# Early expert tiles cut into four parts of eight products instead of eight parts of four

## The diff under test

CHUNKS goes from 8 to 4. In each part TensorE does eight products where it did four; the transposes and the evictions go with the part that holds them. The rule that spreads the parts over the places is the same. The last tile's first four products, formerly its part 0, become a part of their own, "lead", in the same place as before.

```diff
@@ -60,7 +60,7 @@
 SLOTS = 2
 STEPS = ROUNDS_E * 2 * GROUPS
 FROM = 4
-CHUNKS = 8
+CHUNKS = 4
 BIAS = 10
 UPPER = ROUNDS
 LOWER = ROUNDS // 2
@@ -317,7 +317,7 @@
                 parts = [("turn", TER * b)] + [(c, t) for t in range(TER * b, TER * (b + 1) - last) for c in range(CHUNKS)]
                 for n, part in enumerate(parts):
                     table.setdefault(at[n * len(at) // len(parts)], []).append(part)
-            table.setdefault((STEPS - 2, SLOTS - 1), []).append((0, LAST))
+            table.setdefault((STEPS - 2, SLOTS - 1), []).append(("lead", LAST))
             return table
 
         early_at = early_parts()
@@ -608,30 +608,27 @@
             def early_part(c, t):
                 if c == "turn":
                     early_turn_rows(t)
+                elif c == "lead":
+                    pe.wait_ge(ew1_in, 32 * (t + 1))
+                    pe.wait_ge(exT_done, t + 1)
+                    pe.wait_ge(ey_done, t)
+                    early_first(t, 0, 6, range(0, 2))
                 elif c == 0:
                     pe.wait_ge(ew1_in, 32 * (t + 1))
                     pe.wait_ge(exT_done, t + 1)
                     if t > 0:
                         pe.wait_ge(ey_done, t)
-                    early_first(t, 0, 6, range(0, 2))
+                    early_first(t, 0)
                 elif c == 1:
-                    early_first(t, 0, 6, range(2, DC))
+                    early_turn_h(t, 0)
+                    early_first(t, 1)
                 elif c == 2:
-                    early_turn_h(t, 0)
-                    early_first(t, 1, 6, range(0, 2))
-                elif c == 3:
-                    early_first(t, 1, 6, range(2, DC))
-                elif c == 4:
                     early_turn_h(t, 1)
                     pe.wait_ge(ew2_in, 32 * (t + 1))
-                    early_second(t, range(0, 2))
-                elif c == 5:
-                    early_second(t, range(2, 4))
-                elif c == 6:
+                    early_second(t, range(0, 4))
+                else:
                     pe.wait_ge(ehT_done, 2 * t + 2)
-                    early_second(t, range(4, 6))
-                else:
-                    early_second(t, range(6, FC)).then_inc(ey_ps, 1)
+                    early_second(t, range(4, FC)).then_inc(ey_ps, 1)
                     if t % TER < TER - 1:
                         early_turn_rows(t + 1)
 
@@ -901,21 +898,20 @@
 
             def early_part(c, t):
                 flat = "p f q -> p (f q)"
-                if c == 1:
+                if c == 0:
                     act.wait_ge(eh_ps, 2 * t + 1)
                     act.activation(h_sb[:, 0:512], ps[:, 6, :], ACT.Relu).then_inc(eh_done, 1)
-                elif c == 2:
+                elif c == 1:
                     act.wait_ge(ehT_ps, 2 * t + 1)
                     act.activation(hT_sb[:, 0:4, :].rearrange(flat), ps[:, 7, :], ACT.Copy).then_inc(ehT_done, 1)
-                elif c == 3:
                     act.wait_ge(eh_ps, 2 * t + 2)
                     act.activation(h_sb[:, 512:F], ps[:, 6, :], ACT.Relu).then_inc(eh_done, 1)
                     for s in range(2):
                         load_w1(act, 2 * ((t + 1) % TER) + s, w1_at(s), ew1_in)
-                elif c == 4:
+                elif c == 2:
                     act.wait_ge(ehT_ps, 2 * t + 2)
                     act.activation(hT_sb[:, 4:8, :].rearrange(flat), ps[:, 7, :], ACT.Copy).then_inc(ehT_done, 1)
-                elif c == CHUNKS - 1:
+                elif c == 3:
                     if t % TER == 0:
                         act.wait_ge(early_row_gate, t // TER + 1)
                     if t > 1:
@@ -928,7 +924,7 @@
                             load_w2(act, 2 * ((t + 1) % TER) + s, w2_at(s), ew2_in)
                     else:
                         load_w2(act, 1, DC * F, w_in)
-                if c == "turn" or c == CHUNKS - 1 and t % TER < TER - 1:
+                if c == "turn" or c == 3 and t % TER < TER - 1:
                     t = t if c == "turn" else t + 1
                     act.wait_ge(exT_ps, t + 1)
                     act.activation(xT_sb[:, t % 2, :, :].rearrange("p k q -> p (k q)"), ps[:, 7, :],
@@ -1012,7 +1008,7 @@
             normalise(r, k - 1)
             take_pT(r, GROUP * k + 2)
             take_oT(r, k)
-            early_part(1, LAST)
+            early_part(0, LAST)
             normalise(r, k)
 
 
@@ -1023,8 +1019,8 @@
             act.wait_ge(ehT_ps, 2 * LAST + 1)
             act.activation(hT_sb[:, 0:4, :].rearrange("p f q -> p (f q)"), ps[:, 7, :], ACT.Copy).then_inc(ehT_done, 1)
             exp_logits(B - 1)
-            early_part(4, LAST)
-            early_part(CHUNKS - 1, LAST)
+            early_part(2, LAST)
+            early_part(3, LAST)
 
 
             def expert(t, q, par):
@@ -1498,7 +1494,7 @@
                 for t in range(EARLY):
                     if q == early_step.get((0, t)) and 0 < t % TER < TER - 1:
                         early_gather(t + 1)
-                    if t < LAST and q == early_step[(CHUNKS - 1, t)] + 1:
+                    if t < LAST and q == early_step[(3, t)] + 1:
                         early_scatter(t)
 
             def sums(g):
```

## The computation

```python
scores = scale * np.matmul(q, k.transpose(0, 1, 3, 2))
kth = np.partition(scores, -32, axis=-1)[..., -32:-31]
scores = np.where(scores >= kth, scores, -1e9)
attn = softmax(scores)                       # eps in the sum
x = (attn @ v), heads joined: (4, 576, 512)
logits = x @ w_gate;  local = sigmoid(x @ w_local)
for b, s:
    e = argmax(logits[b, s]) if s == 0 or local[b, s] < 0.5 else prev_e
    out[b, s] = softmax(logits[b, s])[e] * (np.maximum(x[b, s] @ w1[e], 0) @ w2[e])
```

## Baseline

| what | value |
|---|---|
| median of 3 runs | 916.6 us (916.04 to 919.87) |
| the profiled execution, its own time | 917.19 us |
| its span in the profile | 915.3 us |
| TensorE busy | 758.8 us, 83% |
| VectorE busy | 707.3 us, 77% |
| ScalarE busy | 513.0 us, 56% |
| GpSimd busy | 519.6 us, 57% |
| chain that ended last, by engine | TensorE 37%, VectorE 27%, issue 22%, ScalarE 8% |

### Profiler output for the unedited kernel

How to read it: one execution, slowest core, us unless ns; L and a number is a source line. 1 busy time by engine, 2 the same in 40 slices (tenths; PEclk the granted TensorE clock), 3 DMA queues, 4 the chain that set the end, 5 groups by cost and what they waited for, 6 DMA issues and landing times.

```text
span 915.3 us, 17305 instructions
## 1 busy us (share of the span) xinstructions
PE 758.8 (83%) x4434; PEld 402.7 (44%) x4435; DVE 707.3 (77%) x2393; ACT 513.0 (56%) x1089; POOL 519.6 (57%) x554
## 2 busy tenths in 40 slices
PE   3675767766699989896999998789988799999995
PEld 1343544444354544453444444334444344444442
DVE  6999999999999999999999999988984621010100
ACT  2767677756488777665777776557676211111110
POOL 2766777675668777675876866566765111111110
PEclk7679688787599999988999998989999899999998
DMA  3091101030137565665667676628669644755810
GB/s 131 8 408 46 54 1 54 3 104 15 63 142 294 210 242 214 270 251 204 237 223 303 235 278 255 243 78 322 254 250 360 268 161 171 276 211 216 342 61 25
DMA packets 23466, 171.21 MB, mean 187 GB/s; under 512 B 5259, under 2 KB 6539, under 8 KB 15184
## 3 DMA queue, kind: packets, MB, share of 16 engines
q10 hardware_dynamic: 6624, 96.47, 26.8%
q1 hardware_dynamic: 12912, 62.43, 18.2%
q0 software_dynamic: 3840, 11.28, 3.6%
HBM read 160.73 MB, written 10.75 MB: 187 GB/s over the span
## 4 chain that ended last, share of the span: by engine, by line
PE 37%; DVE 27%; issue 22%; ACT 8%; POOL 2%; DMA 1%; ACTq 1%; DVEq 0%; POOLq 0%
DVE top L1089 14%; DVE pair L1092 9%; PE ps L754 8%; PE ps L759 8%; PE ps L595 4%; PE ps L604 4%; PE ps L456 4%; PE ps L485 3%; ACT p_sb L836 2%; ACT p_sb L843 2%; PE ps L446 2%; ACT pT_sb L851 1%; PE ps L744 1%; DVE pair L1103 1%; PE ps L588 1%
## 5 line engine op out<-in xcount | busy, mean ns | idle before, releaser
L1089 DVE MAX8 top<-pair 128x8 f32<-128x288 f32 x864 | 338.8, 447 | 16.4 <-POOL pair L1515 15.9
L1092 DVE MATCH_REPLACE8 pair<-top,pair 128x288 f32<-128x288 f32 x576 | 249.2, 442 | 0.0
L1541 POOL TENSOR_TENSOR p_sb<-s_sb,p_sb 128x576 f32<-128x576 f32 x143 | 200.3, 1416 | 56.1 <-ACT p_sb L836 56.1
L456 PE MATMUL ps<-id_sb,p_sb 128*128 128x128 f32 x720 | 121.2, 305 | 95.0 <-ACT p_sb L843 94.7
L851 ACT ACTIVATE pT_sb<-ps 128x640 f32<-128x640 f32 x144 | 101.5, 705 | 111.8 <-PE ps L456 110.0
L456 PEld LDWEIGHTS ps<-id_sb,p_sb 128*128 128x128 f32 x720 | 87.6, 156 | 158.6 <-issue 158.3
L836 ACT ACTIVATE p_sb<-s_sb,edge 128x576 f32<-128x576 f32 x143 | 100.3, 765 | 72.5 <-POOL edge L1536 72.4
L446 PE MATMUL ps<-qk_sb 64*128 64x288 f32 (+1 forms) x640 | 120.6, 497 | 6.0 <-DMA qk_sb<-in_qk 4.2
L1422 DVE TENSOR_SCALAR moe<-ps 128x512 f32<-128x512 f32 x22 | 15.2, 692 | 138.6 <-PE ps L754 138.6
L1508 POOL TENSOR_TENSOR pair<-s_sb 128x864 int32<-128x864 int32 x48 | 103.6, 2159 | 32.1 <-ACT s_sb L828 29.4
L485 PE MATMUL ps<-pT_sb,v_sb 128*64 128x64 f32 (+5 forms) x1152 | 104.3, 335 | 12.0 <-ACT pT_sb L851 12.0
(11 more groups left out here) (155 smaller groups left out, 808.4 us busy)
## 6 DMA issues: line engine op xcount, KB each, us to landing
w_sb<-in_w ACTq DMA_DIRECT2D x46, 2048.0 KB, 10.8
w_sb<-in_w SPq DMA_DIRECT2D x18, 2048.0 KB, 11.4
qk_sb<-in_qk SPq DMA_DIRECT2D x15, 864.0 KB, 4.7
v_sb<-in_v SPq DMA_DIRECT2D x16, 320.0 KB, 4.6
x_dram<-w_sb SPq DMA_DIRECT2D x3, 1024.0 KB, 15.0
qk_sb<-in_qk SPq DMA_DIRECT2D x2, 432.0 KB, 3.7
x_dram<-w_sb SPq DMA_DIRECT2D x1, 768.0 KB, 14.3
x_dram<-w_sb SPq DMA_DIRECT2D x6, 64.0 KB, 14.9
```

What stands on the lines that cost most here:

```text
L456: mm = pe.transpose(ps[:, bank + c // 4, (c % 4) * P:(c % 4 + 1) * P], p_at(n % GROUP)[:, c * P:(c + 1) * P], id_sb[:, :])
L1089: dve.max(top_at(g, j, low, rnd), half_at(g, j, low, rnd)).then_inc(chain, 1)
L1092: dve.match_replace(half_at(g, j, low, rnd + 1), top_at(g, j, low, rnd), half_at(g, j, low, rnd), NEG).then_inc(chain, 1)
L1541: pool.tensor_tensor(p_at(j)[:, 0:S], s_at((GROUP * k + j) % RING), p_at(j)[:, 0:S], ALU.subtract).then_inc(added, 1)
```

## Forecast, written ahead of the run

VectorE was taken to bound the first two batches, TensorE the last. There 3.0 us net and two returns of about 0.7 us made 4.4 us, counted as 3 for VectorE's slack: from 916.6 to 913.4 us, range 908.5 to 918.5.

## Measured

Run time went up by 0.97%.

The kernel with four parts took 926.55 us (median of 4 runs, 925.16 to 926.91) against 917.32 us (median of 4) of the kernel before in the same comparison: ratio 1.0097, 95% interval 1.0073 to 1.012. It is slower by about 9 us.

A forecast was written before the change was run, and what follows sets the result against it.

The forecast's parts named there:

- the 3 us counted: Whole kernel: of 4.4 us in all, capped by VectorE's slack in the last group, 3 us counted as gain.
- In the first two batches nothing is gained, since VectorE sets the pace: First two batches of early tiles: VectorE nearly full (97.33 of 100 us), TensorE with room (84.26), so no gain there.
- The strongest way to the other side: Two whole parts in one group: TensorE passes VectorE's pace in some seven groups, about 921 us; slower by over 0.5%: 0.12.
- the sum: Last batch: 3.0 us net from its last place plus two returns of about 0.7 us, 4.4 us in all.
- The gain in the last batch: Last batch, TensorE at 90.95 us against VectorE's 83.79: fewer returns to ScalarE and an emptied last place, 3 us counted.
- 3.0 us net and two returns of 0.7: Last place falls from 5.6 to 1.94 us, place ahead gains 0.66 us of transposes; two returns to ScalarE go.
- The gain at the end was capped by the 3.0 us: Last group: VectorE's slack of 3.0 us caps much of the 4.4 us, so 3 us counted.

## Review

### Why the prediction was wrong

Forecast was 913.4 us, about 3 us less (916.6 less the 3 us counted is 913.6; the other 0.2 has no term); measured were 926.55 us, 9 us more.

The main cause: with parts of eight products, one or none per place, TensorE's work in the first two batches comes in groups of 16 and 8 products instead of at most 12. A group of 16 takes TensorE 15.6 us, against VectorE's 12.98 us; a light group can't give it back, since VectorE has no spare. Four of the eight heavy groups take 17.4 to 17.6 us, where TensorE's clock had fallen behind an empty place (to 0.57 to 0.66 over the first 4 or 5 us). Together this made VectorE 12.7 us late by the start of the last batch. With the heavy groups evened out to 12 products, nothing left out and three quarters of the parts still of eight products, 0.7 us of it remained and the kernel took 914.76 us. With half of the second part of each heavy group left out 5.4 us remained, with the empty places filled with transposes 5.8 us, with both none (1.9 us early, 912.95 us).

Point by point:

- "In the first two batches nothing is gained, since VectorE sets the pace": this step failed. It took from a mean over 100 us (TensorE 84.26, VectorE 97.33) that TensorE had room, and priced the loss there at nothing. The mean says nothing of one group: the runs show 15.6 us of TensorE in a group against VectorE's 12.98. Room in a light group is lost when the next group is heavy, because the engine that sets the pace can't run ahead: the longest stretches of after between two losses go at 12.98 us a group, as before.
- The strongest way to the other side was named rightly: two whole parts in one group, put at 7.7 us of products against 5.8 (the trace has two blocks of 3.65 us, 7.3), a microsecond lost in some seven groups, about 921 us. It was mis-sized and held too unlikely (slower by over 0.5% had a chance of 0.12). There are eight such groups, and up to the last batch they cost 12.7 us, 1.6 us each in the mean. One missing part is the clock: four of the eight came behind a hole and were granted a lower clock; in the first of them the multiplication by v took 3.51 instead of 1.97 us. No term of the sum had the clock in it, though the change empties places and the kernel before already showed a granted clock of 0.93, below full, between 500 and 600 us.
- The gain in the last batch, where TensorE sets the pace, was forecast at 3 us and is there: with that batch changed alone the kernel took 913.68 us, 3.8 us less than before. The size was right, the way only in part. Some 3.3 us came at the start of the batch: the transposes of the rows and the first part no longer share a place, so that behind a long wait TensorE does the transposes of attention first and not 3.57 us of products; the sum did not have this. About 3.1 us were lost again in evenly heavy groups, and 4.0 us came at the end, where the last place holds 1.94 us of products and no returns (waits of TensorE for ScalarE between two parts), as forecast (3.0 us net and two returns of 0.7).
- The gain at the end was capped by the 3.0 us that VectorE waits in the last group. That was about 1 us too tight: the end of the kernel moved by 4.0 us against VectorE's last whole group. The wait of 3.0 us went, and a longer one for GpSimd ahead of it fell from 7.1 to 5.9 us.

How the 12.7 us divide between load and clock stays open; neither single cure was clean. By the ratios of the runs leaving products out gained 6.2 us and filling the empty places 4.4, where both together gained 13.0. With products left out the clock fell in places where it had not (0.60 instead of 1.00 from 342 to 346 us). With the places filled it still fell to 0.50 in the fourth heavy group of a batch, and of the fillers' gain 4.9 us came in stretches where the changed kernel had lost nothing, against 1.8 us in those with heavy groups. What is shown is that the uneven spread makes the loss. Traces of one placement differ too: with the first two batches as before VectorE was 1.2 us late at the same point.

### What to carry to other kernels

When side work is spread over an engine that is not the bottleneck, count its load in every unit of the bottleneck's pace, not over a stretch: what matters is the heaviest unit, since slack of a lighter one isn't saved up. Coarser pieces save returns to another engine, but leave both heavier units and holes, and a hole can cost clock just ahead of the heavy unit. Here coarse pieces paid in the batch where TensorE sets the pace (913.68 us with that batch alone changed), and in the others a limit of twelve products a group took their loss away (914.76 us).

### What the runs showed of the hardware

More work made the kernel faster: seven fillers of 13 transposes in each of two batches, about 1.5 us each at full clock, took the time from 9 us over the kernel before to about 4.5 us over it. TensorE's clock stayed at 1.00 where it had been 0.66 (270 to 275 us) or 0.50 (395 to 400 us); that this is the way of the gain is argued from such stretches, and no run shows it apart.

VectorE's maximum of two score halves (128x864) takes 1.03 to 1.06 us in most groups, and 2.0 to 3.3 us in 7 groups of 47 before and 4 of 47 after. GpSimd adds the same halves at about that time, and what counts is who comes first. After, VectorE and GpSimd:

```profile
268.29 1.06 DVE L1099 TENSOR_TENSOR pair<-s_sb 128x864 f32<-128x864 f32 x1
...
298.77 3.28 DVE L1099 TENSOR_TENSOR pair<-s_sb 128x864 f32<-128x864 f32 x1
```

```profile
268.32 2.90 POOL L1504 TENSOR_TENSOR pair<-s_sb 128x864 int32<-128x864 int32 x1 [2.38 <-DVE top L1085]
...
298.07 1.00 POOL L1476 DMA_INDIRECT moe<-x_dram,early_in  x1 [0.30 <-issue]
299.10 2.02 POOL L1504 TENSOR_TENSOR pair<-s_sb 128x864 int32<-128x864 int32 x1
301.10 1.04 POOL L1518 TENSOR_SCALAR nmax<-top 128x3 f32<-128x3 f32 x1
```

At 268.29 VectorE was first by 0.03 us and took 1.06 us, and GpSimd's addition took 2.90 instead of 2.02 us. At 298.77 VectorE took 3.28 us and ended 0.93 us after GpSimd's addition. The Trainium skill ("SBUF — State Buffer", "SBUF: two separate sides") states that a VectorE operation with two inputs in SBUF and a GpSimd operation that reads it exclude each other on a shared port pair, and that the one that starts first holds it for its whole instruction. The sizes agree: 2.2 us added for VectorE against GpSimd's 2.02, and 0.9 us added for GpSimd against VectorE's 1.06. The order agrees in the first case. In the second VectorE's operation is shown 0.33 us ahead of GpSimd's addition, but behind the start of GpSimd's indirect transfer at 298.07; which of the two held the ports, no run shows. It is not the cause of the loss: the time over 1.04 us sums to 9.7 us before and 8.5 us after over all 47 groups.
